# Seven block products in place of the plain down products of an expert unit

**Profiler page.** One profiled execution on the slowest core, in us unless ns is written; L12 is line 12 of the kernel. 1 busy time (PEld: TensorE's weight loads), 2 busy tenths in 40 slices (PEclk: granted clock), 3 DMA queues, 4 the chain that ended last, 5 costly groups with the idle time before them and its releaser, 6 DMA issues.

```text
span 2032.8 us, 33080 instructions
## 1 busy us (share of the span) xinstructions
PE 2013.4 (99%) x11030; PEld 1799.4 (89%) x11030; DVE 993.8 (49%) x2054; ACT 690.7 (34%) x1657; POOL 677.6 (33%) x642
## 2 busy tenths in 40 slices
PE   8999999999999999999999999999999999999999
PEld 6778889899899898998998998999989888898998
DVE  6763554553343443433434433434434357766666
ACT  7752122122221221221222222212212354655655
POOL 4456414141422223141424222231414687423210
PEclk9999999999999999999999999999999999999999
DMA  5586654553644644644635545545446578644644
GB/s 161 160 295 258 256 236 160 208 230 153 242 189 179 235 194 172 237 173 193 246 147 231 208 173 223 208 159 237 189 178 258 199 300 305 257 175 192 235 156 155
DMA packets 99147, 424.99 MB, mean 209 GB/s; under 512 B 28432, under 2 KB 28432, under 8 KB 93968
## 3 DMA queue, kind: packets, MB, share of 16 engines
q1 hardware_dynamic: 99088, 424.20, 54.4%
HBM read 386.42 MB, written 37.75 MB: 209 GB/s over the span
## 4 chain that ended last, share of the span: by engine, by line
PE 96%; DVE 2%; issue 1%; ACT 1%; DMA 0%; DVEq 0%; SPq 0%; ACTq 0%
PE bank L636 33%; PE bank L653 31%; PE mix_bank L653 16%; PE mix_bank L636 9%; PE bank L548 2%; PE mix_bank L586 2%; PE bank L569 1%; PE bank L599 1%; DVE h_lo L1179 1%; PE bank L670 0%; PE mix_bank L599 0%; DVE probs L955 0%; DVE h_turn L1165 0%; DVE sums L972 0%; DVE h_gate L1172 0%
## 5 line engine op out<-in xcount | busy, mean ns | idle before, releaser
L636 PE MATMUL bank<-ring,w 128*128 128x384 f32 x3960 | 723.0, 336 | 4.8 <-issue 2.6
L636 PEld LDWEIGHTS bank<-ring,w 128*128 128x128 f32 x3960 | 692.1, 188 | 11.9 <-issue 3.7
L653 PE MATMUL bank<-w,h_hi 128*128 128x512 f32 x1920 | 593.0, 390 | 0.8 <-DVE h_lo L1179 0.8
L813 ACT ACTIVATE h_turn<-bank 128x384 f32<-128x384 f32 x360 | 176.4, 490 | 1025.0 <-PE bank L636 1023.5
L653 PEld LDWEIGHTS bank<-w,h_hi 128*128 128x128 f32 x1920 | 359.4, 188 | 73.3 <-DVE h_lo L1179 1.2
L653 PE MATMUL bank<-w,h_lo 128*128 128x512 f32 x960 | 375.1, 391 | 0.0
L653 PE MATMUL mix_bank<-w,h_hi 128*128 128x512 f32 x960 | 297.2, 391 | 2.9 <-DVE h_lo L1179 2.9
L430 POOL CAST w<-raw 128x512 fp32r<-128x512 f32 x80 | 51.8, 647 | 619.2 <-PE bank L636 619.2
L1085 DVE SCALAR_TENSOR_TENSOR h_lo<-bank,h_hi 128x384 fp32r<-128x384 f32 x288 | 159.5, 554 | 155.5 <-ACT h_hi L818 151.0
L636 PE MATMUL mix_bank<-ring,w 128*128 128x384 f32 x1080 | 216.7, 335 | 0.0
L1108 DVE SCALAR_TENSOR_TENSOR y<-bank,route,y 128x512 f32 x168 | 120.3, 751 | 197.2 <-PE bank L653 195.7
(11 more groups left out here) (111 smaller groups left out, 1757.4 us busy)
## 6 DMA issues: line engine op xcount, KB each, us to landing
ring<-operands SPq DMA_DIRECT2D x420, 768.0 KB, 8.1
operands<-staged SPq DMA_DIRECT2D x42, 768.0 KB, 4.4
raw<-in_wA SPq DMA_DIRECT2D x20, 1024.0 KB, 10.4
raw<-in_wB SPq DMA_DIRECT2D x20, 1024.0 KB, 6.4
k_raw<-in_kT SPq DMA_DIRECT2D x16, 288.0 KB, 2.9
q_raw<-in_qT SPq DMA_DIRECT2D x16, 288.0 KB, 3.3
out<-y SPq DMA_DIRECT2D x18, 256.0 KB, 2.8
vv<-in_v SPq DMA_DIRECT2D x32, 128.0 KB, 2.8
```

Source lines behind the costliest of these rows:

```text
L636: last = nc.tensor.matmul(bank[4 * f + PRODUCT_BANK[i]][:, 0:TOK], w1[:, i, w, c, fs], ring[:, i, x, c, :], start=(c == 0 and s == 0 and i ...
L653: last = nc.tensor.matmul(bank[Y_BANK[SUB * j + n]][:, :], h[:, j, f, ns], w2[:, w, f, :], start=(f == order[0] and s == 0), stop=(f == or ...
L813: nc.scalar.activation(h_turn[:, j, f, :], bank[src][:, 0:TOK], ACT.Copy, scale=scale).then_inc(kept, 1)
```

**Timings so far.**

- time, median of 3 runs: 2033.93 us
- profiled execution, its own time: 2034.59 us
- its span in the trace: 2032.8 us, mean granted clock 0.999
- PE (TensorE matmuls) busy: 2013.4 us, 99%
- PEld (weight loads) busy: 1799.4 us, 89%
- DVE (VectorE) busy: 993.8 us, 49%
- ACT (ScalarE) busy: 690.7 us, 34%
- POOL (GpSimd) busy: 677.6 us, 33%
- chain that ended last: PE 96%, DVE 2%, issue 1%, ACT 1%

**Computes.**

```python
N, D, E, F = (2304, 512, 8, 1024)
...
for e in range(E):
    h = np.maximum(x @ w1[e], 0.0)
    ye = h @ w2[e]
    out += P[:, e:e + 1] * ye
```

**Change tried.** In the units 2 to 14 (13 of the 16 expert units, 39 periods) the down product is a 2 by 2 block product as well: seven block products, each of three rows of 128 tokens, 2 chunks and 3 matmuls, all of 256 columns, in the order DOWN. ScalarE writes the hidden values in float32 to h32; VectorE forms four sums of its blocks; ScalarE makes the seven high halves (`high`), GpSimd five of the low halves (`block_low`) and VectorE two (`low`). P6, P5 and P3 are added in the banks of P1, P4 in those of P7, and VectorE adds what stands in a bank to the halves of y that need it, in 21 adds of 256 columns (`y_add`). GpSimd makes the weights of a unit in seven slots (`block_slot`) instead of four chunks, and `block_unit` sets the order of slots and low halves. The other units keep the plain down product.

```diff
+FIRST_BLOCK, LAST_BLOCK = 2, MOE_UNITS - 2
+BLOCK_UNITS = LAST_BLOCK + 1 - FIRST_BLOCK
+DOWN = (P2, P1, P7, P6, P4, P5, P3)
+
+HIGHS = (P2, P1, P7, P4, P6, P5, P3)
+LOWS_POOL = (P2, P1, P7, P4, P5)
+LOWS_DVE = (P6, P3)
+H_SLOT = {P2: 0, P1: 1, P7: 2, P6: 3, P4: 4, P3: 5, P5: 0}
+
+DOWN_BANK = {P2: (1, 2), P1: (5, 6), P6: (5, 6), P5: (5, 6), P7: (4, 7), P4: (4, 7), P3: (5, 6)}
+DOWN_ADDS = (P6, P4, P5, P3)
+
+Y_ADDS = {"P2": (P2, 0, 0), "P1": (P1, 0, 0), "P7": (P7, 1, 1), "U2": (P6, 1, 0), "P74": (P4, 1, 0),
+          "U4": (P5, 1, 1), "U4P3": (P3, 0, 1)}
+Y_ORDER = [("P1", 0), ("P1", 1), ("P1", 2), ("P7", 0), ("P7", 1), ("P7", 2), ("P2", 0), ("P2", 1), ("P2", 2),
+           ("U2", 0), ("U2", 1), ("U2", 2), ("P74", 0), ("P74", 1), ("P74", 2), ("U4", 0), ("U4", 1), ("U4", 2),
+           ("U4P3", 0), ("U4P3", 1), ("U4P3", 2)]
+Y_BEFORE = {"P2": "P1", "P74": "U2", "U4": "P7"}
+NY = len(Y_ORDER)
+
+
+def y_added(name, n):
+    return Y_ORDER.index((name, n)) + 1
+
+
+
+Y_LAST = {1: y_added("P2", 1), 2: y_added("P2", 2), 4: y_added("P74", 1), 5: y_added("U4P3", 1),
+          6: y_added("U4P3", 2), 7: y_added("P74", 2)}
+
+
...
+        w2_slot, h_slot = 4 * 2 * 2 * HALF_F, 4 * 2 * 2 * TOK
+        w2_block = {i: place(f"w2_block{i}", [PART, 2, 2, HALF_F], F32R,
+                             x2_at[0] + n * w2_slot if n < 3 else w2_at + (n - 3) * w2_slot)[0] for n, i in enumerate(DOWN)}
+        h32 = place("h32", [PART, 2, FC, TOK], F32, staged_at)[0]
+        s3 = place("s3", [PART, 2, TOK], F32, x_sum_at)[0]
+        h_block = [place(f"h_block{n}", [PART, 2, 2, TOK], F32R,
+                         hh_at + n * h_slot if n < 4 else x2_at[1] + (n - 4) * h_slot)[0] for n in range(6)]
+        a11, a12, a21, a22 = h32[:, 0, 2:4, :], h32[:, 0, 0:2, :], h32[:, 1, 2:4, :], h32[:, 1, 0:2, :]
+        h_source = {P2: a12, P1: a11, P7: s3[:, :, :], P4: a22, P6: a11, P5: a21, P3: a12}
...
@@ SyncE
...
             def load_w1(unit):
-                sp.wait_ge(w2_ok, FC * unit)
+                if not isinstance(unit, int) or FIRST_BLOCK < unit <= LAST_BLOCK + 1:
+                    sp.wait_ge(b_ok, PRODUCTS * (unit - FIRST_BLOCK))
+                else:
+                    sp.wait_ge(w2_ok, FC * (plain_unit(unit - 1) + 1))
                 load_w(wA, unit)
 
             def load_w2(unit):
-                sp.wait_ge(w1_ok, PRODUCTS * (unit + 1))
+                sp.wait_ge(w1_ok, PRODUCTS * unit + W1_ORDER.index(P5) + 1)
                 load_w(wB, unit)
...
@@ GpSimd
...
+            def block_sums(v):
+
+                n = v - FIRST_BLOCK
+                pool.wait_ge(w_in, 16 * (2 * v + 2))
+                b11, b12 = raw[:, 2:4, 0:HALF_F], raw[:, 2:4, HALF_F:UF]
+                b21, b22 = raw[:, 0:2, 0:HALF_F], raw[:, 0:2, HALF_F:UF]
+                nc.gpsimd.tensor_tensor(w_sum[:, 0, :, :], b22, b12, ALU.subtract).then_inc(b_diff, 1)
+                pool.wait_ge(b_diff, 4 * n + 1)
+                nc.gpsimd.tensor_tensor(b12, b12, b11, ALU.subtract).then_inc(b_diff, 1)
+                pool.wait_ge(b_diff, 4 * n + 2)
+                nc.gpsimd.tensor_tensor(w_sum[:, 1, :, :], b22, b12, ALU.subtract).then_inc(b_diff, 1)
+                pool.wait_ge(b_diff, 4 * n + 3)
+                nc.gpsimd.tensor_tensor(w_sum[:, 2, :, :], b21, w_sum[:, 1, :, :], ALU.subtract).then_inc(b_diff, 1)
+
+            def block_slot(v, i):
+                n, at = v - FIRST_BLOCK, DOWN.index(i)
+                if i == P4:
+                    pool.wait_ge(b_diff, 4 * (n + 1))
+                src = {P1: raw[:, 2:4, 0:HALF_F], P2: raw[:, 0:2, 0:HALF_F], P6: w_sum[:, 1, :, :],
+                       P3: raw[:, 0:2, HALF_F:UF], P5: raw[:, 2:4, HALF_F:UF], P7: w_sum[:, 0, :, :],
+                       P4: w_sum[:, 2, :, :]}[i]
+                if not isinstance(v, int):
+                    used = pool.to_reg(PRODUCTS * SUB * (PAIR_TILES * n - 1) + SUB * (at + 1))
+                    pool.wait_ge(const_step, 1)
+                    pool.wait_ge(b_down, used)
+                elif v > FIRST_BLOCK:
+                    pool.wait_ge(b_down, PRODUCTS * SUB * (PAIR_TILES * n - 1) + SUB * (at + 1))
+                elif at >= 3:
+                    pool.wait_ge(down, ROWS * FIRST_BLOCK)
+                nc.gpsimd.tensor_copy(w2_block[i][:, 0, :, :], src).then_inc(b_hi, 1)
+                pool.wait_ge(b_hi, PRODUCTS * n + at + 1)
+                nc.gpsimd.tensor_tensor(w2_block[i][:, 1, :, :], src, w2_block[i][:, 0, :, :].bitcast(F32),
+                                        ALU.subtract).then_inc(b_ok, 1)
+
+            def block_low(v, t, i):
+
+                p = PAIR_TILES * (v - FIRST_BLOCK) + t
+                to = h_block[H_SLOT[i]]
+                pool.wait_ge(b_high, PRODUCTS * p + HIGHS.index(i) + 1)
+                nc.gpsimd.tensor_tensor(to[:, 1, :, :], h_source[i], to[:, 0, :, :].bitcast(F32),
+                                        ALU.subtract).then_inc(low_pool, 1)
+
+            def block_unit(v):
+
+                block_slot(v, P2)
+                block_slot(v, P1)
+                block_low(v, 0, P2)
+                block_slot(v, P7)
+                block_slot(v, P6)
+                block_low(v, 0, P1)
+                block_slot(v, P4)
+                block_low(v, 0, P7)
+                block_slot(v, P5)
+                block_low(v, 0, P4)
+                block_slot(v, P3)
+                block_low(v, 0, P5)
+                w1_sums(v + 1)
+                for i in LOWS_POOL:
+                    block_low(v, 1, i)
+                w1_slot(v + 1, P1)
+                w1_slot(v + 1, P2)
+                block_low(v, 2, P2)
+                w1_slot(v + 1, P3)
+                block_low(v, 2, P1)
+                w1_slot(v + 1, P5)
+                block_low(v, 2, P7)
+                w1_slot(v + 1, P6)
+                block_low(v, 2, P4)
+                block_low(v, 2, P5)
+                w1_slot(v + 1, P7)
+                w1_slot(v + 1, P4)
+
...
+            convert_w2(1)
+            w1_sums(FIRST_BLOCK)
+            convert_w1(FIRST_BLOCK)
+            block_sums(FIRST_BLOCK)
+            block_unit(FIRST_BLOCK)
+            block_sums(FIRST_BLOCK + 1)
+            with pool.Fori(FIRST_BLOCK + 1, LAST_BLOCK) as v:
+                block_unit(v)
+                block_sums(v + 1)
+            block_unit(LAST_BLOCK)
+            convert_w2(LAST_BLOCK + 1)
...
@@ TensorE
...
-            def product(u, p, n):
+            def product(u, p, n, behind_block=False):
 
                 i, f = SEQUENCE[n]
+                to = 4 * f + PRODUCT_BANK[i]
                 if f == 0:
-                    pe.wait_ge(w1_ok, PRODUCTS * u + i + 1)
+                    pe.wait_ge(w1_ok, PRODUCTS * u + W1_ORDER.index(i) + 1)
                     pe.wait_ge(ring_in[i], 16 * (p + 1))
                 if i in CONTINUES:
                     pe.wait_ge(kept, len(KEPT) * p + {P6: 1 + 3 * f, P5: 2 + 3 * f, P4: 7 + f}[i])
-                if n == 0:
-                    pe.wait_ge(y_ok, PAIR_ROWS * p + 1)
-                if 4 * f + PRODUCT_BANK[i] in Y_BANK and i not in CONTINUES:
-                    pe.wait_ge(y_ok, PAIR_ROWS * p + Y_BANK.index(4 * f + PRODUCT_BANK[i]) + 1)
+                elif behind_block and to in Y_LAST:
+                    pe.wait_ge(b_y, NY * (p - 1 - FIRST_BLOCK * PAIR_TILES) + Y_LAST[to])
+                elif not behind_block:
+                    if n == 0:
+                        pe.wait_ge(y_ok, PAIR_ROWS * (plain_period(p - 1) + 1) + 1)
+                    if to in Y_BANK:
+                        pe.wait_ge(y_ok, PAIR_ROWS * (plain_period(p - 1) + 1) + Y_BANK.index(to) + 1)
                 fs = slice(f * PART, (f + 1) * PART)
                 for c in range(2):
                     for s, (w, x) in enumerate(((0, 0), (0, 1), (1, 0))):
-                        last = nc.tensor.matmul(bank[4 * f + PRODUCT_BANK[i]][:, 0:TOK], w1[:, i, w, c, fs],
+                        last = nc.tensor.matmul(bank[to][:, 0:TOK], w1[:, i, w, c, fs],
                                                 ring[:, i, x, c, :], start=(c == 0 and s == 0 and i not in CONTINUES),
                                                 stop=(c == 1 and s == 2), skip_group_check=i in CONTINUES)
                 last.then_inc(up, 1)
...
+            def down_product(v, t, i):
+
+                p = PAIR_TILES * (v - FIRST_BLOCK) + t
+                pe.wait_ge(b_ok, PRODUCTS * (v - FIRST_BLOCK) + DOWN.index(i) + 1)
+                if i in LOWS_POOL:
+                    pe.wait_ge(low_pool, len(LOWS_POOL) * p + LOWS_POOL.index(i) + 1)
+                else:
+                    pe.wait_ge(low_dve, len(LOWS_DVE) * p + LOWS_DVE.index(i) + 1)
+                h = h_block[H_SLOT[i]]
+                for n in range(SUB):
+                    if n != 1 and i in DOWN_ADDS:
+                        pe.wait_ge(b_y, NY * p + y_added({P6: "P1", P4: "P7", P5: "U2", P3: "U4"}[i], 1 if n == 0 else 2))
```

(170 more changed lines are left out.)

34 lines of the change are left out of this document (20 added, 14 removed).

**Predicted.** TensorE was taken to bound the kernel where the change acts; a unit grows from 92.8 to 99.2 us by waits for operands, 13 units add 83 us, taken as 76 for overlap: 2110 us, between 2075 and 2145.

**Outcome.** The kernel now needs 10.6% more time.

The kernel takes 2248.95 us after the change (median of 4 runs, 2246.84 to 2252.68) and 2034.59 us before (median of 4 runs): slower by 214 us, ratio 1.1056 with a 95% interval of 1.1036 to 1.1075. The prediction had 2110 us, so direction and kind of the loss were right and its size was a good third of what came.

A forecast was written before the change was run, and what follows sets the result against it.

The forecast's parts named there:

- The gain of shorter matmuls: Down products on TensorE: 126 matmuls at 0.120 us save 1.2 us per period, 47 us in 39, if TensorE never waits.
- operands made between up and down: TensorE's down products wait for them; the first period of a unit takes 4.4 us more than before.
- The step that failed: GpSimd's work after the change: 1.94 us per low half of 768 columns, 0.62 + 1.30 us per weight slot.
- the queue of a first period: GpSimd, behind the first high half at about 11 us: five lows and five slots, 19.5 us, end at 30.5 us or later.
- The lengths of the three periods of a unit: Changed units: 35.3 us for the first period, about 31.6 and 32.3 for the others; 99.2 us instead of 92.8.
- The 7 us taken off at the end: Sum over 13 units: 83 us added, taken as 76 because part of the delays should overlap.
- ScalarE's wide copies: In the other two periods of a unit they hold up the last up product; counted within about 31.6 and 32.3 us.
- a wait of about 0.4 us: End of a unit's first period: TensorE waits about 0.4 us for the adds between two products in the same bank.

**Why the prediction fell short of the loss.**

The main cause of the measured outcome is that the change puts six VectorE instructions per period with both inputs in SBUF beside a GpSimd that works in SBUF most of the time, on the chain that ends with an operand TensorE waits for; the two engines hold each other up (below: the exclusion). With one operand of these six taken from PSUM, and the work kept otherwise, the kernel took 2118.64 us instead of 2248.95: 130 us. Against the kernel with only its matmuls exchanged (1984.39 us) the whole change lost 265 us, and these 130 are the largest part.

- The gain of shorter matmuls was forecast as 47 us (126 matmuls at 0.120 us for 72 at 0.227 us). Right: with the matmuls alone exchanged the kernel before went from 2033.54 to 1984.39 us, 49 us.
- The forecast said that TensorE would wait for operands made between up and down, above all in the first period of a unit, where five low halves and five weight slots stand in turn on GpSimd. Right in kind: without GpSimd's low halves the kernel took 2062.8 us, 186 us less.
- The step that failed is the one that put a duration on this queue. It gave GpSimd 1.94 us for each low half and 1.92 us for each slot, and VectorE and ScalarE their undisturbed times, from instructions of the expert stage of the kernel before, in which VectorE always read a bank. After the change the low half took 2.20 us in the mean and up to 2.59, a cast up to 1.35 instead of 0.61 us, and a sum of blocks 1.55 us in the mean and up to 2.38 instead of 0.96. The forecast had the queue of a first period end 30.5 us after the period's start (five low halves and five slots by its own terms are 19.3 us, not the 19.5 it wrote). It ended at 33.5 us (1034.24 + 2.54 - 1003.31), and with one operand of VectorE's six in PSUM at 29.5 us (967.50 + 1.83 - 939.81). What was missing is that two engines slow each other.
- The lengths of the three periods of a unit were forecast as 35.3, 31.6 and 32.3 us, 99.2 together. They came out at 38.5 (40.7 in four units), 33.7 and 36.3, at least 108.5 together, and with one operand of the six in PSUM at 34.6, 32.0 and 32.5 us, 99.0 together. So the account of the queues was nearly right without the exclusion. That the sums agree to 0.2 us is in part luck: the first period was put 0.7 us too long, and the other two 0.4 and 0.2 us too short. The 7 us taken off at the end, because "part of the delays should overlap", had no measurement behind them; without the exclusion the loss against the kernel before is 85 us, where the sum had 83 before they were taken off.
- The slowing could have been read from the kernel before. In its dense stage one VectorE instruction takes both inputs from SBUF (L1179), and its least, median and longest time are far apart, where the same instruction with a bank as input (L1085) stays between 543 and 561 ns. All 22 cases above 0.6 us run beside GpSimd, as this one:

```profile
L1179 DVE SCALAR_TENSOR_TENSOR h_lo<-h_gate,h_hi x96: 543/557/2210, 1658.2 to 2022.2; 128x384 fp32r<-128x384 f32 x96
...
1678.95 1.84 POOL L479 TENSOR_TENSOR staged<-x,staged 128x768 fp32r<-128x768 f32 x1
1679.00 2.21 DVE L1179 SCALAR_TENSOR_TENSOR h_lo<-h_gate,h_hi 128x384 fp32r<-128x384 f32 x1 [0.59 <-ACT h_hi L892]
```

- The clock was not thought of in the prediction. After the change it stood at half for 109 us. Filler matmuls took this to 24 us and the time only from 2248.95 to 2242.66 us, as the slow matmuls mostly lay where the next operand had to be waited for anyway. Only where the clock fell during the last long wait of a first period, in four of the 13 units, did it cost about 2 us each. A clock seen low in the profile is here a sign of waits, not their cause.
- The rest, in order: from the kernel without exclusion to the one without GpSimd's low halves 56 us (2118.64 to 2062.8), which is for the most part GpSimd's queue. This is a difference of two edits of the changed kernel, and the second leaves VectorE's inputs in SBUF, but its sums took 1.02 us, so little of the exclusion is left on TensorE's path. From there to the matmuls alone 78 us (2062.8 to 1984.39): some 46 us for the adds between two products of one bank, some 16 us for ScalarE's wide copies, which hold up the last up product, and the remainder was not taken apart. The prediction had these as "a wait of about 0.4 us" and as part of its longer periods.

**What to carry to other kernels.**

A saving on the engine that sets the time is the easy half of the sum; the other half is when each new operand is ready, engine by engine and in the order of its queue, and that account is worth making before the change is built. Durations from the profile of the old kernel hold for the new one only while the neighbours stay the same: where a change gives VectorE instructions with two SBUF inputs next to a busy GpSimd, add what the other engine's instruction still has to run (here up to 1.4 us on a VectorE sum and 0.75 us on a GpSimd low half), or keep one operand in a PSUM bank. Look in the old profile for an instruction of the same kind whose times scatter: it shows the slowing before the change is built. If the clock falls behind waits, remove the waits and look again before spending work on the clock.

**What was not expected of the hardware.**

- VectorE and GpSimd held each other up for most of an instruction: 1.84 us became 2.54 for a subtraction on GpSimd, 0.61 became 1.35 for a cast, 0.96 became 2.33 for a VectorE sum. With one operand of VectorE's in PSUM the subtraction took 1820 to 1871 ns, each half of the sum 547 to 559 ns, and the cast beside it 0.60 us.
- The granted clock fell to 1.2 GHz in 24 places, in or after waits of 2.2 to 2.7 us, with TensorE busy 91% of the span; with 1,040 filler matmuls it stood at half for 24 us instead of 109, though the wait of 2.4 us before P1 in each unit was left as it was.
- float32r matmuls of 256 columns with a new 128x128 weight each time started 0.120 us apart, though one load is shown with 0.19 us.
